# The y step and the state update of a woven recurrent attention, with other matmuls

### What does this kernel compute?

```python
for t in range(S):                                   # recurrent attention, per batch and head
    state = alpha[:, :, t, :, None] * state + np.einsum('bhd,bhe->bhde', k[:, :, t], v[:, :, t])
    y[:, :, t] = np.einsum('bhd,bhde->bhe', q[:, :, t], state)
x = y.transpose(0, 2, 1, 3).reshape(B, S, H * D)     # 384 channels
for e in range(E):                                   # mixture, top 2 of 4 experts
    q, k, v = x @ wq[e], x @ wk[e], x @ wv[e]
    a = softmax(causal(scale * q @ k.T))
    out += gate_e * (a @ v @ wo[e])
xn = (out - mean) / np.sqrt(var + 1e-06) * g_ln
result = out + np.maximum(xn @ w_ch1, 0.0) @ w_ch2
```

### Which lines change?

Each row of v in SBUF now pads by whether the head is even (channels at 0 to 47) or odd (0 to 31, and 48 to 63), where before it went by the half of the heads; the weights' rows for tile 2 are placed to match. In the y step all own parts come first, then the state parts, and the wait for the state stands between them. In tile 2 one matmul over all 128 partitions does the state part of a pair of heads. Chunk 0 has no state part. The update is one matmul per head with 64 weight columns and 64 streamed columns, into half of the partitions, and VectorE adds it with one operation over 128 partitions.

```diff
+    def piece_head(kt, piece):
+        return HH * kt + piece % 2 * 2 + piece // 2
...
-            for half, at, d0, d1 in VMOVES:
-                heads = slice(half * HH, half * HH + HH)
-                eng.dma_start(ldv[:, c % LR, heads, at:at + d1 - d0],
-                              v[b, heads, c * P:(c + 1) * P, d0:d1].rearrange("h p d -> p h d"))\
+            for odd, at, d0, d1 in VMOVES:
+                eng.dma_start(ldv_pairs[:, c % LR, :, odd, at:at + d1 - d0],
+                              v_pairs[b, odd, :, c * P:(c + 1) * P, d0:d1].rearrange("n p d -> p n d"))\
...
-                                   (2, slice(at + h // HH * DT, at + h // HH * DT + DT), slice(h * D + QR, (h + 1) * D))):
+                                   (2, slice(h * DT, (h + 1) * DT), slice(h * D + QR, (h + 1) * D))):
...
-                    for hf in range(2):
-                        rows = slice(HP * hf, HP * hf + HP)
-                        upd = psum[rows, banks["update"], 0:NP * 2 * HP].rearrange("p (n a e) -> p n a e", n=NP, a=2)
-                        ins = vec.tensor_tensor(state[rows, :, :], upd[:, :, hf, :], state[rows, :, :], ALU.add)
-                    ins.then_inc(s["state_sum"], 1)
+                    upd = psum[:, banks["update"], 0:NP * HP].rearrange("p (n e) -> p n e", n=NP)
+                    vec.tensor_tensor(state[:, :, :], upd, state[:, :, :], ALU.add).then_inc(s["state_sum"], 1)
...
-                    pe.wait_ge(s["state_done"], b * (UPD + 1) + c + 1)
+                    pe.wait_ge(s[f"ldv{c % LR}"], (b * (NC // LR) + c // LR + 1) * V_IN)
+                    pe.wait_ge(s["sc_masked"], b * 2 * NC + 2 * c + 2)
                     if c < UPD:
                         pe.wait_ge(s["kn_done"], b * UPD + c + 1)
-                    pe.wait_ge(s[f"ldv{c % LR}"], (b * (NC // LR) + c // LR + 1) * V_IN)
-                    pe.wait_ge(s["sc_masked"], b * 2 * NC + 2 * c + 2)
                     if c > 0:
                         pe.wait_ge(s["xt_lo"], b * NC + c)
-                    for kt, kinds in ((0, [0]), (1, [0]), (2, [0, 1])):
-
-                        for second in kinds:
-                            for part in ("own", "state"):
-                                for piece in range(4):
-                                    h = HH * (kt if kt < 2 else second) + piece % 2 * 2 + piece // 2
-                                    cols = slice(0, QR) if kt < 2 else slice(QR, HP)
-                                    dst = tiles(banks["y"])[piece * QR:(piece + 1) * QR, kt, :]
-                                    first, final = second == 0 and part == "own", second == kinds[-1] and part == "state"
-                                    rows = slice(HP * (h % 2), HP * (h % 2) + HP)
-                                    if part == "own":
-                                        mm(dst, ldv[:, c % LR, h, cols], am[:, h // 2, h % 2, :], start=first, stop=final)
-                                    else:
-                                        ins = mm(dst, state[rows, h // 2, cols], qs(c, banks)[rows, h // 2, :],
-                                                 start=first, stop=final)
+                    for kt, kind in ((0, 0), (1, 0), (2, 0), (2, 1)):
+                        for piece in range(4):
+                            h, cols = (piece_head(kt, piece), FIRST) if kt < 2 else (2 * piece + kind, REST)
+                            ins = mm(tiles(banks["y"])[piece * QR:(piece + 1) * QR, kt, :], ldv[:, c % LR, h, cols],
+                                     am[:, h // 2, h % 2, :], start=kt == 0, stop=c == 0 and (kt, kind) != (2, 0),
+                                     skip_group_check=True)
+                    if c > 0:
+                        pe.wait_ge(s["state_done"], b * (UPD + 1) + c + 1)
+                        for n in range(NP):
+                            mm(tiles(banks["y"])[n * QR:(n + 1) * QR, 2, :], state[:, n, REST], qs(c, banks)[:, n, :],
+                               start=False, stop=True, skip_group_check=True)
+                        for kt in range(2):
+                            for piece in range(4):
+                                h = piece_head(kt, piece)
+                                rows = slice(HP * (h % 2), HP * (h % 2) + HP)
+                                ins = mm(tiles(banks["y"])[piece * QR:(piece + 1) * QR, kt, :], state[rows, h // 2, FIRST],
+                                         qs(c, banks)[rows, h // 2, :], start=False, stop=True, skip_group_check=True)
                     ins.then_inc(s["y_done"], 1)
...
                     for n in range(NP):
-                        ins = mm(psum[:, banks["update"], n * 2 * HP:(n + 1) * 2 * HP], kn[:, n, :],
-                                 ldv[:, c % LR, 2 * n:2 * n + 2, :].rearrange("p h d -> p (h d)"),
-                                 start=True, stop=True)
+
+                        for hf in range(2):
+                            rows = slice(HP * hf, HP * hf + HP)
+                            ins = mm(psum[rows, banks["update"], n * HP:(n + 1) * HP], kn[:, n, rows],
+                                     ldv[:, c % LR, 2 * n + hf, :], start=True, stop=True)
                     ins.then_inc(s["upd_done"], 1)
```

More of the change, by code:

```diff
@@ L53, in build_program @@
     HH = H // 2
+    FIRST, REST = slice(0, QR), slice(QR, HP)
+    def piece_head(kt, piece):
+        return HH * kt + piece % 2 * 2 + piece // 2
     def piece_of(h):
@@ L256, in build_program @@
         ldv = sb("ldv", [P, LR, H, HP])
+        ldv_pairs = ldv[:, :, :, :].rearrange("p r (n a) e -> p r n a e", a=2)
+        v_pairs = v.rearrange("b (n a) t d -> b a n t d", a=2)
         state = sb("state", [P, NP, HP])
@@ L406, in _ @@
                 g.memset(ld[:, r, LQ:LA, :, D:HP], 0.0)
-            g.memset(ldv[:, :, 0:HH, D:HP], 0.0)
-            g.memset(ldv[:, :, HH:H, QR:HP - DT], 0.0).then_inc(s["pads_set"], 1)
+            for r in range(LR):
+                g.memset(ldv_pairs[:, r, :, 0, D:HP], 0.0)
+                ins = g.memset(ldv_pairs[:, r, :, 1, QR:HP - DT], 0.0)
+            ins.then_inc(s["pads_set"], 1)
             g.memset(ld[:, :, LA, :, D:HP], 1.0).then_inc(s["pads_set"], 1)
```

### Where does the old version spend its time?

The page is one execution under the profiler, slowest core; times in us unless marked ns, Lnnn a source line. Parts: engine busy times, 40 slices in busy tenths (PEclk is TensorE's granted clock), DMA queues, the critical chain, the costliest instruction groups (busy, mean ns, idle before and its releaser), DMA issues.

```text
span 842.3 us, 18286 instructions
## 1 busy us (share of the span) xinstructions
PE 770.3 (91%) x6640; PEld 689.3 (82%) x6640; DVE 516.6 (61%) x1449; ACT 285.3 (34%) x725; POOL 94.5 (11%) x135
## 2 busy tenths in 40 slices
PE   2777989999999989899999999999999998989995
PEld 2554888898888878899787888899888897889995
DVE  3993688446666478736666468844666658863321
ACT  0111576421111367522111157732111146742210
POOL 9984000010000000001000000001000000000000
PEclk8995999999999999999999999999999999999998
DMA  9984200003534400001435220000253030000000
GB/s 179 169 178 77 76 1 2 2 1 57 77 58 71 103 1 2 1 1 39 58 68 65 60 76 1 2 2 20 39 75 58 2 95 0 2 1 1 20 20 19
DMA packets 123121, 37.46 MB, mean 44 GB/s; under 512 B 118512, under 2 KB 118752, under 8 KB 123024
## 3 DMA queue, kind: packets, MB, share of 16 engines
q1 hardware_dynamic: 116512, 25.58, 19.0%
q0 software_dynamic: 3344, 10.23, 3.9%
q10 hardware_dynamic: 3168, 0.39, 0.5%
HBM read 25.17 MB, written 4.72 MB: 35 GB/s over the span
## 4 chain that ended last, share of the span: by engine, by line
PE 73%; DVE 11%; issue 6%; ACT 5%; DMA 2%; SPq 2%; DVEq 0%; POOL 0%; ACTq 0%; POOLq 0%
PE psum L1035 18%; PE psum L1048 17%; PE psum L928 6%; PE psum L895 4%; PE psum L897 4%; PE psum L977 4%; PE psum L931 3%; PE psum L965 3%; PE psum L1008 3%; PE psum L872 2%; DVE x_all L604 2%; DMA ld<-in_k_dram 2%; PE psum L852 2%; PE psum L907 2%; DVE nm L725 2%
## 5 line engine op out<-in xcount | busy, mean ns | idle before, releaser
L1035 PE MATMUL psum<-qk,w 128*128 128x256 f32 x1296 | 184.2, 286 | 0.0
L1048 PE MATMUL psum<-w,qk 128*128 128x384 f32 x864 | 179.5, 344 | 0.2
L1035 PEld LDWEIGHTS psum<-qk,w 128*128 128x128 f32 x1296 | 168.6, 188 | 2.6 <-issue 1.2
L1048 PEld LDWEIGHTS psum<-w,qk 128*128 128x128 f32 x864 | 145.0, 188 | 3.6 <-issue 2.3
L786 DVE SCALAR_TENSOR_TENSOR qk<-psum,qk 128x256 fp32r<-128x256 f32 x144 | 60.9, 423 | 139.6 <-ACT qk L564 138.2
L564 ACT ACTIVATE qk<-psum 128x256 fp32r<-128x256 f32 x144 | 55.2, 383 | 251.3 <-PE psum L1035 251.3
L491 ACT ACTIVATE x_all<-psum 128x512 fp32r<-128x512 f32 (+3 forms) x152 | 65.8, 455 | 134.5 <-PE psum L897 110.0
L604 DVE TENSOR_TENSOR x_all<-psum,x_all 128x512 fp32r<-128x512 f32 (+3 forms) x152 | 75.5, 510 | 37.4 <-ACT x_all L491 35.5
L604 DVE TENSOR_TENSOR qk<-psum,qk 64x384 fp32r<-64x384 f32 (+1 forms) x88 | 48.9, 556 | 41.5 <-ACT qk L491 40.4
L526 ACT ACTIVATE fs<-psum,nm 128x640 f32<-128x640 f32 (+2 forms) x96 | 60.9, 635 | 25.3 <-DVE nm L725 24.4
L965 PE MATMUL psum<-ident,fs 128*128 128x128 f32 x336 | 54.5, 279 | 10.9 <-DVE x_all L604 6.0
(11 more groups left out here) (113 smaller groups left out, 1061.0 us busy)
## 6 DMA issues: line engine op xcount, KB each, us to landing
q_swap<-qk SPq DMA_DIRECT2D x32, 192.0 KB, 3.3
ld<-in_alpha_dram SPq DMA_DIRECT2D x24, 192.0 KB, 3.3
ld<-in_q_dram SPq DMA_DIRECT2D x24, 192.0 KB, 4.2
ld<-in_k_dram SPq DMA_DIRECT2D x24, 192.0 KB, 4.5
stage<-in_moe_w_ch_dram POOLq DMA_DIRECT2D x12, 384.0 KB, 4.8
out_dram<-x_wide POOLq DMA_DIRECT2D x24, 192.0 KB, 2.4
ldv<-in_v_dram SPq DMA_DIRECT2D x22, 96.0 KB, 4.3
ldv<-in_v_dram SPq DMA_DIRECT2D x22, 64.0 KB, 3.5
```

Of the source, the lines that this page charges most:

```text
L1035: ins = mm(bank(B_UP[m % 2], MT), w1[:, wa, kt, f * P:(f + 1) * P], xnt[:, xa, kt, c0:c0 + MT], start=kt == 0 and wa == xa == HI, stop=kt ...
L1048: ins = mm(bank(B_ACC[t], DM), hid(m)[:, ha, t * P:(t + 1) * P], w2[:, wa, f, :], start=f == 0 and ha == wa == HI, stop=f == FT - 1 and wa ...
```

### How long did it take before?

| what | value |
|---|---|
| median of 3 runs | 841.92 us (839.39 to 842.07) |
| profiled execution, its own time | 843.98 us |
| its span in the trace | 842.3 us |
| TensorE busy (matmuls) | 770.3 us, 91% of the span, 6640 records |
| TensorE busy (weight loads) | 689.3 us, 82% |
| VectorE busy | 516.6 us, 61% |
| ScalarE busy | 285.3 us, 34% |
| share of TensorE in the chain that ended last | 73% |

### What did the forecast say?

TensorE was taken as the bound. Saving 9.6 us in the three woven batches and 4 us in the first gives 13.6 us, less about 1.5 us for new waits: 842 - 12 = 830 us, range 824 to 837 us.

### Did it help?

The edit saved 3.2% of the run time.

The kernel after takes 814.4 us (median; 811.93 to 815.08) against 841.25 us before in the same comparison. The ratio is 0.968, 95% interval 0.965 to 0.971: 27 us less, and 23 to 29 us by the interval. The forecast was 830 us, with 824 to 837 as its range.

The account below looks back on a forecast made before the run.

Parts of the forecast that it names:

- What bounds it: Woven stretch: TensorE is busy 49.44 of 50.00 us, so work taken off it shortens the time by its full length.
- A set of four matmuls costs 0.36 us: Y step: one set less in five chunks, four less in chunk 0; 3.2 us a batch, 9.6 for three woven batches.
- The update: State update: eight records costing 0.89 us become sixteen smaller ones at 0.85 to 1.0 us, nothing gained or lost in sum.
- The strongest way to the other side: Update halves do not overlap: 1.78 us each, 17.8 us more in all, near 846 us; slower by over 0.3% given 0.06.
- The first batch, alone, gains about 4 us: First batch, without weaving: 1.0 us in each of about four chunks, little of chunk 0's 1.4 us; together 4 us.
- Own parts no longer wait for the state: First batch's y steps: own parts start without the state, counted within the 1.0 us a chunk saved there.
- 1.5 us lost to new waits: VectorE: an allowance of about 1.5 us for new waits of the shorter stages, taken off the gain.

### Why the time fell by twice what was forecast

**The main cause: TensorE pays 0.13 to 0.14 us at each change of the matmuls' tile shape (rows by columns of weights) within the y step, and the old y step changed it eight times a chunk, the new one twice.** A set of four 32-column matmuls costs 0.22 us behind a set of its own shape and 0.35 to 0.36 behind another. Before: eight sets, own parts (masked scores times v) of 128 rows alternating with state parts of 64, each behind another shape, 8 x 0.355 = 2.84 us. After: seven sets and two changes (128 by 128 to 128 by 32, then to 64 by 32), 7 x 0.22 + 2 x 0.135 = 1.81 us, and 1.80 was measured. Three runs of altered kernels hold this up. With only the order of the old 32 matmuls changed, own parts first, the y step took 2.02 us and the kernel 827.0 us against 840.1. Alternating as before but never twice in a row into the same PSUM columns, sets stayed at 0.35 us and the kernel at 841.8. Alternating as before but with every state matmul over 128 rows (so that it summed two heads), sets took 0.22 us and the kernel 821.5 us against 841.5. The Trainium skill, page "TensorEngine Tiling (Array Packing)", section "Key Properties", says it as a rule: "Changing tiling mode (not just tile) drains the TensorE". The traces here agree as far as the price goes, 0.13 to 0.14 us into a small shape; that the engine is draining in this time no run here shows.

Point by point:

- *What bounds it: TensorE, in the stretch where the next batch's recurrence runs between the MLP's matmuls.* Right. It stayed 49.70 of 50.00 us busy, and the woven batches shortened by 7.1, 7.2 and 7.4 us.
- *A set of four matmuls costs 0.36 us, and the change saves nine sets a batch, 3.2 us.* This is the step that failed. The count was right, the price was not the set's own: 0.22 us was, and the rest was paid for standing behind another shape. The sums by line of the third woven batch give 16.97 us for y before and 10.01 after, 6.96 us less in place of 3.2, and 21 us in three batches in place of 9.6. Nine sets less are only 9 x 0.22 = 2.0 us of it. The term that the forecast did not have is 37 changes of shape less (six in each of five chunks, seven in chunk 0), 37 x 0.135 = 5.0 us. The runs bear this out: the old matmuls in grouped order take 12.1 us of a batch, so the order is worth 4.9 us and the merged and omitted matmuls 2.1.
- *The update: sixteen records with half the columns, 0.85 to 1.0 us, so nothing gained.* The size was wrong: it took 0.61 us where 0.89 stood. But it now has a shape of its own, 128 by 64, and the MLP group behind it takes 1.26 us in place of 1.07, so most of that is given back. With the update alone put back to four matmuls of 128 by 128 the last two woven batches took 0.7 and 0.8 us more, by which I estimate 2.3 us for the three.
- *The strongest way to the other side: the halves of an update do not overlap, 0.111 us a record.* It did not happen: 0.61 us for sixteen records is 0.038 each. The 846 us given for it is also off by the forecast's own terms, since 830 + 17.8 is 848; it leaves out the 1.5 us of waits.
- *The first batch, alone, gains about 4 us.* Its share of the measured 27 us is about 5.5, by difference from the 21.6 of the woven batches. The two profiles show more, its projections starting at 68.8 in place of 79.4 us, but they differ in the granted clock as well (0.90 against 0.78 from 42 to 79.4 us), and a kernel with the same matmuls in another alternating order, which took the same time as the kernel before (841.8 us), started them at 76.3 us. So the size in this batch is known to some 3 us. Part of it is given back in this trace: the v projections wait 2.91 us, until the gate weights, whose last transfer lands at 75.2 us, and the copies queued behind them are done.
- *Own parts no longer wait for the state, which helps the first batch.* Not shown. With the wait put back at the front the kernel took 816.5 us against 814.4, with intervals that overlap, and the last two y steps of its first batch waited 1.97 and 1.60 us, against 1.53 and 1.66 without it. VectorE makes the masked scores, which the own parts need, after it has scaled the state: ahead of the last of these y steps the kernel after ends the scaling at 63.96 us and the masks at 65.62, and the own parts start at 65.72, so there the moved wait has nothing to hide. Whether it has elsewhere stays open.
- *1.5 us lost to new waits.* More in this trace: the 2.91 us ahead of the v projections, and twice a new gap of 0.52 us within the projections behind a woven stage, after their first eleven matmuls, about 4 us, less the 0.5 us by which the gaps ahead of these projections shrank. In the kernel with the update alone put back neither was there; why, no run shows.

So the direction and the bound were right, and the gain was more than twice the forecast because a price read off one row held a cost of its neighbour. The row to compare stood in the same trace: an MLP group takes 1.05 us behind its like and 1.24 behind a y step.

### What carries over to other kernels?

Where small matmuls of different tile shapes share TensorE, group them by shape; the order costs nothing to change, and here it alone was worth 13 us of 840, 10 to 17 by the interval. Before a row's duration is taken as the price of an operation, compare it with the same operation behind a neighbour of its own kind, and look at the group behind as well. A smaller shape in the midst of full-size matmuls pays on its way in and out, so its own shorter time is not its gain: the update became 0.28 us shorter and, between MLP groups, gained 0.08.

### What did the hardware show that was not expected?

- A change of tile shape costs 0.13 to 0.14 us in the first set behind it when it goes into a 32-column shape (0.35 to 0.36 against 0.22 us), and 0.18 to 0.2 us in the group of 128 by 128 matmuls behind when it goes back (1.24 against 1.06 us, 1.26 against 1.07). A change of rows alone pays it (128 by 32 to 64 by 32), and one of columns alone (128 by 32 or 128 by 64 back to 128 by 128).
- The new update pays on its way in as well, and equally from 64 by 32 (0.61 us) and from 128 by 128 (0.62). In the trace of the kernel after its pairs of records start 0.058 us apart once it runs; eight pairs are 0.46 us, which leaves about 0.15 us for the change.
- The price hardly depends on the clock. In the first batch, at a granted clock of 0.50 (the level of 1.2 GHz), the alternating y step took 4.67 us for eight sets, 0.58 each, and four own sets in grouped order took 1.87 us; by these two a set costs 0.43 us there, twice the 0.22 at clock 1.00, and a change 0.15 to 0.16.
- Four fp32 matmuls side by side of 32 columns each cost 0.22 us for 128 streamed columns whether they have 128 rows or 64.
- Splitting each 128 by 128 matmul of the update, with 128 streamed columns, into two with 64 weight columns and 64 streamed columns doubles the records and takes 0.61 us in place of 0.89, but with the MLP group behind it 1.88 in place of 1.96.
